# Decayed attention with expert routing: reordered matmul groups, interleaved routing chains, moved weight halves

**Profiler page.** How to read it: one execution, slowest core, us unless ns; L and a number is a source line. 1 busy time by engine, 2 the same in 40 slices (tenths; PEclk the granted TensorE clock), 3 DMA queues, 4 the chain that set the end, 5 groups by cost and what they waited for, 6 DMA issues and landing times.

```text
span 345.0 us, 6786 instructions
## 1 busy us (share of the span) xinstructions
PE 337.2 (98%) x2558; PEld 304.9 (88%) x2558; DVE 236.2 (68%) x513; ACT 177.2 (51%) x300; POOL 68.9 (20%) x66
## 2 busy tenths in 40 slices
PE   8999999979999999999999999999999999999996
PEld 7888888869989889899899898998999898889986
DVE  5779999986974826818629357277183799999910
ACT  2334555514734635628346357274473887577422
POOL 3634899944000000000000000000220650000000
DMA  7999999343894593693764936937321450100112
GB/s 192 417 410 405 403 404 399 139 170 124 279 339 175 161 345 121 262 330 124 252 234 125 349 138 235 345 113 259 108 63 48 139 155 30 61 32 30 65 61 91
DMA packets 31148, 70.15 MB, mean 203 GB/s; under 512 B 2704, under 2 KB 3216, under 8 KB 30608
## 3 DMA queue, kind: packets, MB, share of 16 engines
q1 hardware_dynamic: 26192, 59.25, 47.4%
q0 software_dynamic: 1920, 6.29, 5.5%
q10 hardware_dynamic: 3008, 4.22, 3.3%
HBM read 55.08 MB, written 14.68 MB: 202 GB/s over the span
## 4 chain that ended last, share of the span: by engine, by line
PE 85%; DVE 8%; ACT 2%; DMA 2%; issue 2%; POOL 0%; SPq 0%; DVEq 0%; ACTq 0%; POOLq 0%
PE bank L1274 81%; DMA qkv_sb<-qkv 2%; DVE w_raw L1205 2%; PE bank L1431 2%; ACT w_raw L771 1%; DVE scores_sb L914 1%; DVE w_sp L1169 1%; DVE bank L961 1%; DVE member_rank L959 1%; ACT w_raw L773 1%; PE bank L1344 1%; DVE w_raw L1220 0%; DVE hold L958 0%; PE bank L1477 0%; DVE x_all L1177 0%
## 5 line engine op out<-in xcount | busy, mean ns | idle before, releaser
L1274 PE MATMUL bank<-w_sp,h_sp 128*128 128x512 f32 (+1 forms) x480 | 106.8, 381 | 0.1
L1274 PEld LDWEIGHTS bank<-w_sp,h_sp 128*128 128x128 f32 x480 | 86.4, 188 | 16.8 <-DVE w_raw L1220 0.3
L1274 PE MATMUL bank<-x_sp,w_sp 128*128 128x256 f32 x768 | 93.6, 283 | 0.0
L1274 PEld LDWEIGHTS bank<-x_sp,w_sp 128*128 128x128 f32 x768 | 93.1, 192 | 0.5
L1004 DVE TENSOR_TENSOR w_sp<-w_raw,w_sp 128x1024 fp32r<-128x1024 f32 x63 | 74.4, 1221 | 11.8 <-ACT w_sp L631 11.5
L631 ACT ACTIVATE w_sp<-w_raw 128x1024 fp32r<-128x1024 f32 x68 | 68.5, 1056 | 13.6 <-PE bank L1274 13.6
L1084 DVE SCALAR_TENSOR_TENSOR h_sp<-bank,h_sp 128x512 fp32r<-128x512 f32 x32 | 22.0, 689 | 57.4 <-ACT h_sp L670 57.4
L670 ACT ACTIVATE h_sp<-bank 128x512 fp32r<-128x512 f32 x32 | 19.1, 598 | 46.5 <-PE bank L1274 46.5
L574 POOL DMA_INDIRECT x_all<-y_slots,early_u x3 | 3.8, 1277 | 165.2 <-DMA y_slots<-y_out 164.6
L1274 PE MATMUL bank<-w_sp 128*128 128x384 f32 x192 | 35.5, 338 | 0.5 <-ACT w_sp L757 0.5
L1274 PEld LDWEIGHTS bank<-w_sp 128*128 128x128 f32 x192 | 33.5, 188 | 2.0 <-DVE w_sp L1169 0.8
(11 more groups left out here) (147 smaller groups left out, 381.5 us busy)
## 6 DMA issues: line engine op xcount, KB each, us to landing
w_raw<-w SPq DMA_DIRECT2D x32, 1024.0 KB, 5.7
qkv_sb<-qkv SPq DMA_DIRECT2D x22, 512.0 KB, 12.4
x_slots<-zeros SPq DMA_DIRECT2D x4, 1024.0 KB, 15.0
x_in<-x_slots SPq DMA_DIRECT2D x7, 512.0 KB, 6.8
y_slots<-y_out ACTq DMA_DIRECT2D x7, 512.0 KB, 5.5
out<-x_in SPq DMA_DIRECT2D x11, 256.0 KB, 2.0
w_raw<-w_val SPq DMA_DIRECT2D x1, 1024.0 KB, 5.2
w_raw<-w_out SPq DMA_DIRECT2D x1, 1024.0 KB, 6.3
```

Source lines behind the costliest of these rows:

```text
L1274: return nc.tensor.matmul(o, lhsT, rhs, start=start, stop=stop, skip_group_check=free)
```

**Old kernel.**

| | before |
|---|---|
| time, median of 3 | 347.49 us (347.07 to 347.79) |
| span of the profiled execution | 345.0 us |
| PE / DVE / ACT / POOL busy | 337.2 / 236.2 / 177.2 / 68.9 us |
| DMA | 70.15 MB, mean 203 GB/s |
| PE idle, waiting for ranks, 0 to 125 us | 0.9 + 0.8 us |

**Reference program.**

```python
intra = einsum('bhij,bhjd->bhid', einsum('bhic,bhjc->bhij', qb, kb) * Dmask, vb)
inter = einsum('bhid,bhde->bhie', qb * lam_pow, kv_state)        # block by block
kv_state = lam_block * kv_state + einsum('bhsd,bhse->bhde', kb * rev_pow, vb)
...
logits = x @ w_gate; local_gate = sigmoid(x @ w_local)
e = argmax(logits[s]) if s == 0 or local_gate[s] < 0.5 else prev_e
out[s] = softmax(logits[s])[e] * (relu(x[s] @ w1[e]) @ w2[e])
...
return (sigmoid(causal_conv(x)) * (x @ w_val)) @ w_out
```

**Modification.** On TensorE the two small routing matmuls move: `route` behind the scores, `transpose_pick` behind the logits. The first tile runs `within` ahead of `keys_values`. On VectorE the three routing chains are merged into one function that takes their instructions in turn, and from the third tile on the state's addition comes behind it. Half 1 of weight unit 1 goes from GpSimd to VectorE, and half 0 of unit 2 stays on GpSimd but behind the last scatters. The router columns are loaded into a tile of their own and copied, the convolution constants are loaded at tile 4, and the constants on VectorE are set up in another order. The fifth qkv load and one scaling wait for the first keys-and-values matmuls.

```diff
-        iota8_ps = ps_kv[:, PAIRS * D:PAIRS * D + E]
...
+        iota8_ps = ps_pick[:, P + E:P + 2 * E]
...
+                if t == RING:
+                    sp.wait_ge(kv_ok, 1)
                 load_tile(t)
...
-                if half >= 0:
+                if 0 <= half < 3:
                     split_lo_half(half // 2, half % 2)
...
             for t in range(TILES - LATE, TILES):
                 scatter(t)
+            split_lo_half(2, 0)
...
-            act.dma_start(w_x[:, :, P:P + E + 1], w_router).then_inc(router_in, 16)
-            act.dma_start(conv_c[:, :, :], conv_t).then_inc(conv_in, 16)
+            act.dma_start(w_router_sb[:, :, :], w_router).then_inc(router_in, 16)
...
+            act.wait_ge(router_in, 16)
+            nc.scalar.activation(w_x[:, :, P:P + E + 1], w_router_sb[:, :, :], ACT.Copy).then_inc(w_x_ok, 1)
...
             for t in range(TILES + 1):
+                if t == 4:
+                    act.dma_start(conv_c[:, :, :], conv_t).then_inc(conv_in, 16)
...
+            def routing(placed, run, chosen):
+                place, experts, choose = placed is not None, run is not None, chosen is not None
+                if experts:
...
+                    held = mark(nc.vector.tensor_copy(hold[:, r, :], ps_pick[Q:Q + E, 0:P]))
+                if choose:
...
+                    nc.vector.max(top_v[:, q, :], logit[:, chosen, 0:E])
+                    topped = mark(nc.vector.tensor_scalar(fresh[:, q, :], ...))
+                if place:
...
+                    fared = mark(nc.vector.tensor_scalar(far[:, p, :], ...))
+                    nc.vector.tensor_copy(route_tok[:, placed, :], ps_route[:, 0:E + 2])
+                if experts:
+                    dve.wait_ge(dve_step, held)
+                    joined = mark(nc.vector.tensor_tensor_scan(member[:, r, :], ...))
+                if choose:
+                    dve.wait_ge(dve_step, topped)
+                    found = mark(nc.vector.max_index(top_i[:, q, :], ...))
...
             for t in range(TILES):
...
-                if t < KEPT:
+                if t < B and t < KEPT:
                     add_state(t)
-                if 3 <= t < TILES - LATE + 3:
-                    place(t - 3)
-                if t >= 1:
-                    choose(t - 1)
-                if t >= 2:
-                    run_experts(t - 2)
+                routing(t - 3 if 3 <= t < TILES - LATE + 3 else None, t - 2 if t >= 2 else None, t - 1 if t >= 1 else None)
+                if B <= t < KEPT:
+                    add_state(t)
 
             hot_slots(TILES - 4)
             sum_logits(TILES - 1)
-            choose(TILES - 1)
-            run_experts(TILES - 2)
+            routing(None, TILES - 2, TILES - 1)
             hot_slots(TILES - 3)
-            run_experts(TILES - 1)
+            routing(None, TILES - 1, None)
...
             x_parts(first, 0)
+            split_lo(1, slice(UNIT // 2, UNIT), (hi_ok[1], 2), lo_ok[1])
...
             for t in range(TILES):
                 scores(t)
-                if t < B:
+                if t >= 3:
+                    route(t - 3)
+                if t == 0:
                     warm(2, ps_route)
                 if t >= 1:
                     rows_and_logits(t - 1)
+                if t >= 2:
+                    transpose_pick(t - 2)
                 if t >= B:
                     between(t)
+                if t == 0:
+                    within(t)
                 if t < KEPT:
                     keys_values(t)
-                if t >= 3:
-                    route(t - 3)
-                if t >= 2:
-                    transpose_pick(t - 2)
-                within(t)
+                if t:
+                    within(t)
```

More of the change, by code:

```diff
@@ L82, in moe_kernel @@
         w_x = sb("w_x", [P, DT, P + E + 1])
+        w_router_sb = sb("w_router_sb", [P, DT, E + 1])
         conv_c = sb("conv_c", [P, DT, TAPS])
@@ L168, in moe_kernel @@
         ps_kv, ps_xT, ps_pick, ps_route = bank[4:8]
-        iota8_ps = ps_kv[:, PAIRS * D:PAIRS * D + E]
-        ones8_ps = ps_kv[:, PAIRS * D + E:PAIRS * D + 2 * E]
-        ones_ps = ps_pick[0:E, P:2 * P]
+        ones_ps = ps_pick[0:E, P:P + 1].broadcast_to([E, P])
+        iota8_ps = ps_pick[:, P + E:P + 2 * E]
+        ones8_ps = ps_pick[:, P + 2 * E:P + 3 * E]
         rank = ps_pick[0:E, 2 * P:4 * P].rearrange("p (q n) -> p q n", q=2)
@@ L499, in scale_qk @@
                 pool.wait_ge(kv_in[slot], 16 * (t // RING) + 16)
+                if t == 2:
+                    pool.wait_ge(kv_ok, 1)
                 nc.gpsimd.tensor_tensor(k_scaled[:, par].rearrange("p a (s d) -> p (a s) d", s=2),
@@ L886, in _, with decays, mask @@
             nc.vector.memset(route_rhs[:, :].bitcast(F32), 0.0)
+            nc.vector.memset(hold[:, :, :], 0.0)
             link(nc.vector.memset(no_add[:, :], 0.0))
-            dve.wait_ge(lam_in, 16)
+            nc.vector.memset(fresh_below[0:1, :], ALWAYS_FRESH)
+            dve.wait_ge(ident_ok, 2)
+            dve.wait_ge(consts_ok, 5)
+            nc.vector.tensor_copy(iota8_ps, iota8[:, :])
+            nc.vector.memset(ones8_ps, 1.0)
+            nc.vector.memset(ps_pick[0:E, P:P + 1], 1.0)
+            nc.vector.tensor_copy(route_rhs[0:E, 0:E], ident[0:E, 0:E])
+            nc.vector.tensor_copy(route_rhs[0:E, E:E + 1], iota_col[:, :])
+            nc.vector.memset(route_rhs[Q:Q + E, E:E + 2].bitcast(F32), 1.0)
+            dve.wait_ge(lam_in, 16)
+            def decays(s):
+                for h in range(s, H, 2):
+                    last = nc.vector.tensor_tensor_scan(decay[:, s, h // 2, :], lam_all[:, h:h + 1].broadcast_to([P, P]),
+                                                        ident[:, :], 0.0, ALU.mult, ALU.add)
+                return last
+            def mask(t, s):
+                dve.wait_ge(scores_ok, 2 * t + s + 1)
+                if t >= 2 and s == 0:
+                    dve.wait_ge(xT_ok, t - 1)
+                nc.vector.tensor_tensor(scores_sb[:, t % 2, s].rearrange("p a n -> p (a n)"),
+                                        ps_scores[s][:, :], decay[:, s].rearrange("p a n -> p (a n)"),
+                                        ALU.mult).then_inc(masked_ok, 1)
+            decays(0)
+            link(decays(1))
+            nc.vector.tensor_copy(k_decay[:, :, :], decay[:, :, :, P - 1:P].rearrange("p s a o -> p a (s o)")).then_inc(decay_ok, 1)
+            mask(0, 0)
+            mask(0, 1)
             for s in range(2):
@@ L892, in _ @@
             link(last)
[L893 to L916, removed]
+            for a in range(PAIRS):
+                last = nc.vector.tensor_tensor_scan(q_decay[:, a, :], lam_pair[:, a:a + 1].broadcast_to([P, P]),
+                                                    no_add[:, :], 1.0, ALU.mult, ALU.add)
+            last.then_inc(q_decay_ok, 1)
             def add_state(t):
@@ L952, in run_experts @@
-            def run_experts(t):
-                q = t % 2
-                dve.wait_ge(pickT_ok, t + 1)
-                if t >= 2:
[L957 to L972, removed]
+            def mark(ins):
+                steps[0] += 1
+                ins.then_inc(dve_step, 1)
+                return steps[0]
@@ new lines, in routing @@
+            def routing(placed, run, chosen):
+                place, experts, choose = placed is not None, run is not None, chosen is not None
+                if experts:
+                    r = run % 2
+                    dve.wait_ge(pickT_ok, run + 1)
+                    if run >= 2:
+                        dve.wait_ge(route_ok, run - 1)
+                    held = mark(nc.vector.tensor_copy(hold[:, r, :], ps_pick[Q:Q + E, 0:P]))
+                if choose:
+                    q = chosen % 2
+                    dve.wait_ge(logit_ok, chosen + 1)
+                    nc.vector.max(top_v[:, q, :], logit[:, chosen, 0:E])
+                    topped = mark(nc.vector.tensor_scalar(fresh[:, q, :], logit[:, chosen, E:E + 1], fresh_below[:, 0:1],
+                                                          None, ALU.is_lt))
+                if place:
+                    p = placed % 2
+                    dve.wait_ge(route_ok, placed + 1)
+                    fared = mark(nc.vector.tensor_scalar(far[:, p, :], ps_route[:, E + 1:E + 2], float(CAP), FAR,
+                                                         ALU.is_gt, ALU.mult))
+                    nc.vector.tensor_copy(route_tok[:, placed, :], ps_route[:, 0:E + 2])
+                if experts:
+                    dve.wait_ge(dve_step, held)
+                    joined = mark(nc.vector.tensor_tensor_scan(member[:, r, :], hold[:, r, :], ps_pick[0:E, 0:P],
+                                                               member_f[:, r, P - 1:P] if run >= B else 0.0,
+                                                               ALU.mult, ALU.add))
+                if choose:
+                    dve.wait_ge(dve_step, topped)
+                    if chosen == B - 1:
```

(54 more changed lines are left out.)

**Predicted.** Up to 58 us it took TensorE and the DMA engines as limits, then VectorE as ordering the attention's end. Terms 1.2 + 0.7 + 1.2 = 3.1 us took 347.5 to 344.4 us; it predicted 344.3 us, range 342.4 to 346.2.

**After the run.** The edit cost 0.71% of the run time.

The changed kernel takes 350.09 us (349.45 to 350.27), the kernel before 347.37 us beside it: a ratio of 1.0071, with a 95% interval of 1.0050 to 1.0092. It is slower, by 2.7 us in the medians and by about 2.5 us in the ratio. The profiled execution of the changed kernel has a span of 348.4 us, against 345.0 us before.

A forecast was written before the change was run, and what follows sets the result against it.

The forecast's parts named there:

- the moved halves fall into idle time: Behind the last ranks at 75.24 us: the moved halves fall into idle time of VectorE and GpSimd.
- TensorE runs on without a gap: Behind 75.24 us TensorE is continuous through the experts, so the gain stays to the end.
- 1.2 us from a lighter router load: First 12 us: contiguous router load and later convolution constants free 1.2 us for the whole transfer queue, and so for tile 10.
- TensorE's saved work would buy nothing ahead of tile 10: Before 57.91 us: queued transfers set when tile 10 starts, so TensorE work saved per tile buys little; counted as nothing.
- 0.7 us from an earlier mask of tile 10: From 57.91 us: interleaved chains ready VectorE's mask with the scores, then TensorE's five groups per tile limit; 0.7 us.
- 1.2 us from hiding the last choice behind the ranks: Attention's tail: the last tile's choice runs alone from 70.27 to 71.49 us; interleaving hides that 1.22 us, counted as 1.2.
- The idle time of 1.04 us: Attention's tail: TensorE was said to stand idle 1.04 us for the last ranks at 75.24 us.
- The rival named in the forecast: State's addition behind routing delays next keys-and-values matmuls some 0.3 us in each of eight tiles, 350 us; chance of slower 0.08.

**Why the prediction was wrong.**

The forecast was 344.3 us, and the kernel took 350.09 us, slower than the 347.37 us before.

**The main cause is a 1 MB weight load that now runs among the last scatters; the weight half moved from GpSimd to VectorE releases it there.** The forecast said that the moved halves fall into idle time and that TensorE runs on without a gap once the experts have begun. The first part looks at the engines, and no wait of TensorE is put down to them there. The second part failed. The half is the last reader of a weight buffer. On GpSimd it ended at 62.7 us and the next 1 MB went into that buffer from 68.2 us on, with no scatter issued until 78.1 us. On VectorE it ends at 79.3 us and the 1 MB goes out at once, between the third and the fourth of the last scatters. The fourth lands after 7.41 us, and the rows are loaded 7.46 us behind its issue (3.74 us before). The second expert's rows, which wait for it, come 2.90 us after TensorE asks for them, and behind that wait TensorE runs at the lower clock, which costs another 1.59 us; the attention had become shorter by 1.40 us. With the load issued behind the rows and all else as changed, the kernel took 344.95 us, 0.9948 of the kernel before. With that half moved alone in the kernel before, it took 348.67 us, against 346.88 us (one scatter was there also held on GpSimd, by some 1.06 us, as told below).

Putting the half back is no cure by itself. With it on GpSimd again and all else as changed, the wait for the second expert's rows was gone, but the kernel took 348.51 us: the half then stood between the earlier scatters, the first expert's rows were loaded from 68.54 us on instead of 66.42 us, and TensorE waited 2.2 us for those.

**What did not cause it.** The other moved half, on GpSimd right behind the scatters, is not what delays the last one: with it put back ahead of them that scatter still took 7.28 us, TensorE waited 2.80 us, and the kernel took 348.27 us. That this kernel is faster than the changed one goes with the clock, which fell in one of its four runs and in all four of the changed kernel; whether the half has a part in that is open. A stall of GpSimd did not hold the last scatter either: on GpSimd the last four scatters of the changed kernel take 0.97 to 0.99 us each, as before. The Trainium skill, in "SBUF — State Buffer", section "SBUF: two separate sides", describes a trap in which certain VectorE operations lock GpSimd out of the port that it needs to write the descriptors of its own transfers. A delay of that kind shows in one place only: with the half moved alone in the kernel before, one scatter took 2.03 us on GpSimd instead of 0.97 us, while VectorE ran the half beside it. What made it is not shown, and the changed kernel has none.

**How the load holds the scatter back** is shown only as far as this: moving the load takes the delay away. The delay is 7.46 − 3.74 = 3.7 us, more than the 2.6 us that 1 MB takes at 400 GB/s. The DMA engines are busy until about 86 us (share 0.73 from 85 to 86 us, 0.05 in the next), 5.5 us behind the last scatter's issue; before, it was until about 84 us (0.63 from 83 to 84 us, 0.16 in the next), some 2 us behind it. So most of the delay is time in which data still moves. The Trainium skill, in "DMA: Bandwidth & Descriptors", section "Queues, rings and completion order", says that a DMA engine takes packets from its queues in turn, and that the signal of a finished transfer lands only behind all earlier writes of that engine, whatever their queue. The traces agree with that in direction; no run here separates the two parts.

**The start.** The forecast had 1.2 us from a lighter router load, for all queued transfers. The first scores came 0.69 us earlier, so the term was too large, and it did not last: tile 10, still bound by its qkv transfer, started at 58.33 us instead of 57.91 us, and TensorE waited 4.8 us for qkv in the attention, 0.4 us before. In three other profiles with the same attention tile 10 started at 57.54 to 58.05 us, and in one with the attention of before at 58.54 us, so no gain is left there that stands out from the spread of the profiles. That TensorE's saved work would buy nothing ahead of tile 10 was right. The lead went in the transfers: up to 12 us the queues had moved 0.18 MB more than before, but up to 60 us the same amount (22.55 MB, 22.56 before, summed over the stretches). Most of it went between 30 and 40 us, at 389 GB/s against 400 with the DMA engines as full (1.03). Why is open; no run here tests it.

**The end of the attention.** The forecast had 0.7 us from an earlier mask of tile 10 and 1.2 us from hiding the last choice behind the ranks. From the scores of tile 10 to those of tile 11 the time fell from 4.92 to 4.39 us, by 0.53 us; from there to the last ranks it fell from 12.41 to 11.15 us, by 1.26 us. With the later start of tile 10 (0.42 us) that makes 1.37 us. So the mechanism was right here and the sizes nearly so; of the 3.1 us forecast it is the 1.2 us of the start that did not come. With the load moved, the kernel kept 1.93 us (346.88 to 344.95). The idle time of 1.04 us that the forecast read at the last ranks is that of the weight loads; the matmuls waited 0.84 us there, as they still do after the change.

**The rival named in the forecast**, that the state's addition behind the routing would hold back the next matmuls, at 350 us, gave the right time by luck: TensorE's waits after the change show none for the state.

**What to carry to other kernels.**

Before moving work that is off the critical path, look at the buffer that it is the last to read: its end starts the next transfer into that buffer, and a queue issues it wherever that falls. Put a large load that nobody needs soon behind the small transfers that the next stage waits for, in the order of the queue, not by the chance of when a buffer comes free. A stage that got shorter asks for its inputs sooner, so the transfers that just made it before are the first to check.

**What was unexpected of the hardware.**

- One load of 1 MB issued 1.20 us ahead of a scatter of 256 KB doubled the time until that scatter's rows could be read, from 3.74 to 7.46 us (7.33 and 6.50 us in two other kernels where such a load met the last scatter).
- A wait of 2.8 to 2.9 us on TensorE is followed by the lower clock in some executions and not in others. After the change all four runs had a mean clock of 0.994 or 0.995; with the GpSimd half put back ahead of the scatters, nearly the same wait (2.80 us) left it at 0.999 to 1.0 in three of four.
- VectorE's subtraction of a weight half took 1.21 us by itself and 3.51 to 3.56 us when GpSimd did the same operation (2.42 us) at that time: nearly the sum of both. With the load moved, no wait of TensorE followed from it.
- The GpSimd instruction of a scatter took 2.03 us instead of 0.97 us in the one case where a VectorE half of 1.21 us began 0.03 us ahead of it (80.71 and 80.74 us). Where the half began 0.07 to 0.11 us behind it, in three other kernels, the scatter took 0.97 to 0.98 us.
